# Odd raw queries copied at the end of ScalarE's turn; another order of work from the last pair to the feed-forward

## What was changed

ScalarE's `odd_queries` moves from behind `states` to the end of the turn. The last pair's state product comes after 6 chunk transposes in place of 12, the copies on ScalarE and VectorE and the scan follow that order, and both groups of logits come behind all chunks. The c transposes use four PSUM banks in place of two. `Gq_hi`, `Gq_lo` and the c copies come ahead of the casts of w_out, two of which (in place of four) are made before the feed-forward; the rest follow one per step. The first wait of ScalarE is for a count of 2 in place of 1.

```diff
@@ -543,18 +543,17 @@
             for n in range(4):
                 x_back(n)
             intra(NP - 1)
-            for n in range(4, 12):
+            for n in range(4, 6):
                 x_back(n)
             inter(NP - 1)
-            for n in range(12, 18):
+            for n in range(6, 24):
+                if n == 18:
+                    pe.wait_ge(y_ev, 4 * NP)
                 x_back(n)
             pe.wait_ge(consts_ld, 32)
-            pe.wait_ge(y_ev, 4 * NP)
             logits(0)
-            for n in range(18, 24):
-                x_back(n)
+            logits(1)
             logits_back(0)
-            logits(1)
             logits_back(1)
 
             for m in range(NCH // 4):
@@ -617,16 +616,16 @@
             def c_back(m):
 
                 pe.wait_ge(cst_done, 6)
-                if m >= 2:
-                    pe.wait_ge(cT_dve if m % 2 else cT_act, m // 2)
+                if m >= 4:
+                    pe.wait_ge(cT_dve if m % 2 else cT_act, 1)
                 for x in range(4):
-                    mm = pe.transpose(ps[:, 4 + m % 2, x * P:(x + 1) * P], cst[:, 4 * m + x, :, :].rearrange("p a s -> p (a s)"), id_sb[:])
+                    mm = pe.transpose(ps[:, 4 + m % 4, x * P:(x + 1) * P], cst[:, 4 * m + x, :, :].rearrange("p a s -> p (a s)"), id_sb[:])
                 mm.then_inc(cT_mm, 1)
 
             slots_back(0)
+            slots_back(1)
             c_back(0)
             c_back(1)
-            slots_back(1)
 
             pe.wait_ge(sT_ready, 8)
             pe.wait_ge(wi_ld, 16)
@@ -786,8 +785,6 @@
                     odd_keys(E)
                 if has_p:
                     states(last)
-                if has_n:
-                    odd_queries(N)
                 if has_l:
                     spread_decay(L, par)
                     scores_on(L, par)
@@ -797,8 +794,10 @@
                     last_scores(L)
                     even_queries(L)
                     keys_out(L)
-
-            act.wait_ge(setup_pool, 1)
+                if has_n:
+                    odd_queries(N)
+
+            act.wait_ge(setup_pool, 2)
             odd_queries(0)
             body(-1, 1, has_p=False, has_l=False)
             body(0, 0, has_p=False)
@@ -816,15 +815,13 @@
                 b, x = 2 * m // 6, 2 * m % 6
                 nc.scalar.copy(xT[:, b, :, x * P:(x + 1) * P], ps[:, (2 * m) % 4, 0:3 * P].rearrange("p (c t) -> p c t", c=3)).then_inc(xt_act, 1)
 
-            for m in range(6):
+            for m in range(3):
                 x_back(m)
             outputs(NP - 1)
-            for m in range(6, 9):
+            for m in range(3, 12):
                 x_back(m)
             act.wait_ge(lt_mm, 1)
             nc.scalar.copy(LT_sb[:, 0, :], ps[:, AUX, 0:LB]).then_inc(lt_act, 1)
-            for m in range(9, 12):
-                x_back(m)
             for g in range(2):
                 act.wait_ge(l_mm, g + 1)
                 if g:
@@ -852,7 +849,7 @@
             def c_back(m):
 
                 act.wait_ge(cT_mm, m + 1)
-                nc.scalar.copy(cT[:, m * 512:(m + 1) * 512], ps[:, 4, :]).then_inc(cT_act, 1)
+                nc.scalar.copy(cT[:, m * 512:(m + 1) * 512], ps[:, 4 + m % 4, :]).then_inc(cT_act, 1)
 
             def w_part(f):
 
@@ -862,12 +859,12 @@
 
             c_back(0)
             act.wait_ge(cst_done, 6)
-            for f in range(4):
-                w_part(f)
             act.wait_ge(gq_mm, 1)
             nc.scalar.copy(Gq_hi[:], ps[:, 0, :]).then_inc(gq_hi, 1)
             c_back(2)
+            w_part(0)
             c_back(4)
+            w_part(1)
 
             def G_columns(j):
                 act.wait_ge(g_mm, j + 1)
@@ -890,8 +887,8 @@
                     if not (first and f < 4):
                         act.wait_ge(acc_mm, n * FT + (f - 3))
                     nc.scalar.copy(ghi[:, f % 4, :], g_sb[:, f % 2, :]).then_inc(ghi_done, 1)
-                    if first and f < FT - 4:
-                        w_part(f + 4)
+                    if first and f < FT - 2:
+                        w_part(f + 2)
                     if f == 0 and not first:
                         rows_out(n)
 
@@ -1108,15 +1105,14 @@
                 b, x = (2 * m + 1) // 6, (2 * m + 1) % 6
                 nc.vector.tensor_copy(xT[:, b, :, x * P:(x + 1) * P], ps[:, (2 * m + 1) % 4, 0:3 * P].rearrange("p (c t) -> p c t", c=3)).then_inc(xt_dve, 1)
 
-            for m in range(2):
+            x_back(0)
+            scan(NP - 1)
+            for m in range(1, 12):
                 x_back(m)
-            scan(NP - 1)
-            for m in range(2, 12):
-                x_back(m)
+            dve.wait_ge(lt_mm, 2)
+            nc.vector.tensor_copy(LT_sb[:, 1, :], ps[:, AUX + 1, 0:LB]).then_inc(lt_dve, 1)
             dve.wait_ge(l_act, 1)
             nc.vector.tensor_reduce(dsum4[:, 0, :], L_sb[:, 0:12, :].rearrange("p c s -> p s c"), AX_X, ALU.max).then_inc(half_max, 1)
-            dve.wait_ge(lt_mm, 2)
-            nc.vector.tensor_copy(LT_sb[:, 1, :], ps[:, AUX + 1, 0:LB]).then_inc(lt_dve, 1)
             dve.wait_ge(l_mm, 2)
             nc.vector.tensor_reduce(dsum4[:, 1, :], ps[:, 7, 0:3 * P].rearrange("p (c s) -> p s c", s=NSLOT), AX_X, ALU.max).then_inc(half_max, 1)
             dve.wait_ge(half_max, 2)
@@ -1187,16 +1183,16 @@
             def c_back(m):
 
                 dve.wait_ge(cT_mm, m + 1)
-                nc.vector.tensor_copy(cT[:, m * 512:(m + 1) * 512], ps[:, 5, :]).then_inc(cT_dve, 1)
+                nc.vector.tensor_copy(cT[:, m * 512:(m + 1) * 512], ps[:, 4 + m % 4, :]).then_inc(cT_dve, 1)
 
             c_back(1)
             dve.wait_ge(so_mm, 2)
-            w_rest(0)
-            w_rest(1)
             dve.wait_ge(gq_hi, 1)
             nc.vector.tensor_tensor(Gq_lo[:], ps[:, 0, :], Gq_hi[:].bitcast(F32), ALU.subtract).then_inc(gq_lo, 1)
             c_back(3)
             c_back(5)
+            w_rest(0)
+            w_rest(1)
             for j in (1, 3):
                 dve.wait_ge(g_mm, j + 1)
                 nc.vector.tensor_copy(G[:, j * 512:(j + 1) * 512], ps[:, j, :]).then_inc(g_dve, 1)
```

## What the kernel has to compute

```python
for t in range(S):                                   # S = 768, per head, D = 48
    state = alpha[:, :, t, :, None] * state + np.einsum('bhd,bhe->bhde', k[:, :, t], v[:, :, t])
    y[:, :, t] = np.einsum('bhd,bhde->bhe', q[:, :, t], state)
x = y.transpose(0, 2, 1, 3).reshape(3072, 384)
logits = x @ phi                                     # 32 slots
d = softmax of logits over the tokens                # slot_input = d.T @ x, per expert relu(. @ w1) @ w2
c = softmax of logits over the slots
x = c @ slot_out
h = x @ w_in                                         # 384 x 2048
out = where(h > 0, h, exp(min(h, 0)) - 1) @ w_out    # 2048 x 384
```

## The kernel as it stood

| what | value |
|---|---|
| time, median of 3 runs | 541.16 us (540.26 to 541.62) |
| the profiled execution: its own time, its span | 539.88 us, 537.9 us |
| PE busy | 462.6 us (86%) |
| DVE busy | 382.0 us (71%) |
| ACT busy | 263.4 us (49%) |
| ACT's `QK<-qr` copy (16 times) | 8.8 us busy, 89.3 us idle ahead of it, 82.0 of them for the DMA into `qr` |
| chain that ended last, by engine | PE 59%, issue 16%, DMA 11%, ACT 5%, DVE 4% |
| chain, by line | `DMA qr<-in_q` 8%, `DMA wo_sb<-in_moe_w_out` 3% |
| mean granted TensorE clock | 0.892 of full speed |
| the same from 180 to 194 us; 350 to 538 us | 0.74; 1.00 |
| DMA, GB/s in the six slices from 228.6 us on (13.4 us each) | 96, 292, 380, 373, 400, 206 |

### One profiled run, no edit

The page is one execution under the profiler, slowest core; times in us unless marked ns, Lnnn a source line. Parts: engine busy times, 40 slices in busy tenths (PEclk is TensorE's granted clock), DMA queues, the critical chain, the costliest instruction groups (busy, mean ns, idle before and its releaser), DMA issues.

```text
span 537.9 us, 20519 instructions
## 1 busy us (share of the span) xinstructions
PE 462.6 (86%) x8612; PEld 417.0 (78%) x8612; DVE 382.0 (71%) x637; ACT 263.4 (49%) x493; POOL 60.9 (11%) x98
## 2 busy tenths in 40 slices
PE   2688776788777879879799699999999999999996
PEld 2677666777776778767334399999999999999996
DVE  5777776787777786744633699787777877777872
ACT  1145555555555445755202566554544544544541
POOL 0321222333332332000000000000000000000000
PEclk9996877777777775779899989999999999999999
DMA  7544444555555554238999500010100100100101
GB/s 156 150 118 105 100 109 105 118 127 127 127 127 127 127 128 122 66 96 292 380 373 400 206 0 1 7 54 1 59 0 0 58 0 0 58 0 1 58 1 58
DMA packets 50002, 55.73 MB, mean 104 GB/s; under 512 B 28336, under 2 KB 41904, under 8 KB 49584
## 3 DMA queue, kind: packets, MB, share of 16 engines
q1 hardware_dynamic: 49968, 55.29, 35.4%
HBM read 50.56 MB, written 4.72 MB: 103 GB/s over the span
## 4 chain that ended last, share of the span: by engine, by line
PE 59%; issue 16%; DMA 11%; ACT 5%; DVE 4%; SPq 3%; POOL 1%; DVEq 0%; POOLq 0%; ACTq 0%
PE ps L661 13%; PE ps L662 13%; PE ps L663 12%; DMA qr<-in_q 8%; PE ps L371 7%; PE ps L644 4%; SPq L274 3%; DMA wo_sb<-in_moe_w_out 3%; PE ps L449 2%; PE ps L437 2%; PE ps L585 2%; DVE QK L922 2%; ACT sc_out L725 1%; ACT decay L769 1%; PE ps L569 1%
## 5 line engine op out<-in xcount | busy, mean ns | idle before, releaser
L661 PE MATMUL ps<-whi,ghi 128*128 128x384 f32 x384 | 129.7, 338 | 2.2 <-DVE glo L1227 2.2
L662 PE MATMUL ps<-wlo,ghi 128*128 128x384 f32 x384 | 129.6, 337 | 0.0
L663 PE MATMUL ps<-whi,glo 128*128 128x384 f32 x384 | 128.7, 335 | 0.0
L922 DVE TENSOR_TENSOR QK<-QK,T 128x768 f32<-128x768 f32 (+1 forms) x80 | 73.7, 922 | 39.4 <-ACT qf L749 17.7
L881 ACT ACTIVATE e_sb<-ps 128x512 f32<-128x512 f32 x96 | 57.5, 600 | 89.9 <-PE ps L644 89.9
L371 PE MATMUL ps<-QK 48*64 48x64 f32 (+2 forms) x3072 | 74.6, 261 | 18.7 <-DVE sc L933 13.3
L371 PEld LDWEIGHTS ps<-QK 48*64 48x64 f32 (+1 forms) x3072 | 67.3, 172 | 26.8 <-issue 24.9
L661 PEld LDWEIGHTS ps<-whi,ghi 128*128 128x128 f32 x384 | 72.5, 189 | 3.6 <-issue 3.4
L662 PEld LDWEIGHTS ps<-wlo,ghi 128*128 128x128 f32 x384 | 72.5, 189 | 3.6
L663 PEld LDWEIGHTS ps<-whi,glo 128*128 128x128 f32 x384 | 72.5, 189 | 0.0
L1215 DVE SCALAR_TENSOR_TENSOR g_sb<-ps,e_sb 128x512 f32<-128x512 f32 x96 | 66.4, 692 | 3.3
(11 more groups left out here) (116 smaller groups left out, 571.8 us busy)
## 6 DMA issues: line engine op xcount, KB each, us to landing
w1a<-in_moe_w SPq DMA_DIRECT2D x16, 512.0 KB, 5.0
al<-in_alpha SPq DMA_DIRECT2D x32, 144.0 KB, 2.8
qr<-in_q SPq DMA_DIRECT2D x32, 144.0 KB, 3.7
kr<-in_k SPq DMA_DIRECT2D x32, 144.0 KB, 3.1
v_sb<-in_v SPq DMA_DIRECT2D x64, 72.0 KB
w2a<-in_moe_w SPq DMA_DIRECT2D x4, 1152.0 KB, 13.4
w2b<-in_moe_w SPq DMA_DIRECT2D x3, 1536.0 KB, 15.3
out_y<-o_sb SPq DMA_DIRECT2D x6, 768.0 KB, 3.5
```

The lines of the kernel that those rows point to most:

```text
L661: pe.matmul(ps[:, a, 0:DM], g_h, whi[:, f, :], start=(f == 0), stop=False)
L662: pe.matmul(ps[:, a, 0:DM], g_h, wlo[:, f, :], start=False, stop=False)
L663: mm = pe.matmul(ps[:, a, 0:DM], g_l, whi[:, f, :], start=False, stop=(f == FT - 1))
L922: return nc.vector.tensor_tensor(out_, a, b, ALU.mult)
```

## Expected

The prediction took the loop to be bound by the round trip between engines, with no engine full. From 541.2 us it took 18 us for the loop and 3 us for the rest: 520 us, between 511 and 531 us.

## On the chip

Change in run time: -6.1%.

| | before | after |
|---|---|---|
| time, median | 541.13 us (540.26 to 541.62) | 508.67 us (506.32 to 514.11) |
| ratio, 95% interval | | 0.9387 (0.9348 to 0.9427) |
| the profiled execution: its own time, its span | 539.88, 537.9 us | 507.83, 505.9 us |
| PE, DVE, ACT busy | 86, 71, 49% | 88, 75, 53% |
| mean granted TensorE clock of the span | 0.892 | 0.934 |

The kernel is 32.5 us faster, 11 us beyond the 520 us that were predicted and outside the range. The last two rows of the table say where: 31.3 of the 32.0 us that the span lost are gone when the last pair's keys are copied (this copy starts at 239.54 us before, 208.28 after), and 0.7 us come later. The ratio is taken over fast runs and leaves out the slow one of 514.11 us, which the median includes.

A forecast was written before the change was run, and what follows sets the result against it.

The forecast's parts named there:

- Who waits for whom: In the loop, outputs and the keys' transposes wait behind ScalarE's query copy; moved, outputs starts 2.0 us sooner.
- The gain of a turn: In the loop, moving the query copy saves 1.3 us in each of about 14 turns, 18 us.
- the floor: Loop turn without the query copy, 217.62 to 229.84, 12.2 us long, taken as where the gain stops.
- The copy in series: At the end of ScalarE's loop turn, the moved query copy adds 0.55 us in series.
- The shading: Loop gain per turn cut from 1.5 to 1.3 us, for TensorE's partly higher clock and inter ending late.
- Behind the loop: After the loop, state product 1 to 2 us sooner and casts off the path to Gq_hi, together about 3 us.
- The 1.75 us of casts: Ahead of the feed-forward, casts that waited for w_out leave the path to Gq_hi; 1 us of it taken.
- The rival: In the loop, outputs bound by TensorE at its lower clock: each turn only gains 0.55 us, 546 us; chance of slower 0.03.

## Afterwards

### Why the prediction found the cause and missed the size

**What made the kernel faster.** ScalarE copied the odd queries of the next pair near the head of its turn and stood for their transfer (82.0 us of idle time in the whole kernel before). `outputs`, which empties the banks that the keys' transposes need, started 1.0 to 4.1 us late behind it, 2.4 us on average, in the 13 turns in which it happened. With that copy alone moved to the end of the turn, the kernel took 511.3 us against 541.7, which is 30.4 of the whole change's 32.5 us. When `outputs` was made 1.5 us late again, with no wait for the transfer ahead of it, the kernel went from 508.7 to 529.0 us.

**Who waits for whom: right.** The forecast said that `outputs` would start as soon as TensorE has the state products, that no work of the turn needs the copied queries, and that a gain of far over 0.3% follows. After the change `outputs` starts 0.03 to 0.04 us behind those products in every turn of the loop. The Trainium skill states the premise in "PSUM — Partial Sum Buffer", section "Engine vs sequencer instructions": "ScalarE/VectorE/GpSimdE queues are strict FIFO". The trace agrees: before, the decay and score copies, ready earlier, came only after the query copy at 184.14.

**The gain of a turn: this is the step that failed.** The forecast took 1.3 us for each of about 14 turns, 18 us. Measured are 2.5 us in each of 12 turns (14.37 to 11.84), 30.3 us. It had come from a turn without the copy, 12.2 us long, to which 0.55 us were added back for the copy in its new place, and the gain of 1.5 us that this left was shaded to 1.3. What the runs say of the three parts:

- *The clock, at which the floor fails.* The turn that served as the floor ran at a mean clock of 0.78 (217.62 to 229.84 us), and the sum has no term for a change of the clock in the loop. With less idle time in the turn it rose from 0.75 to 0.86. Five of the 12 new turns, at 0.73 to 0.79, take 12.7 to 12.8 us, what the floor gave (12.2 + 0.55 = 12.8); the other seven, at 0.94 to 1.00, take 10.9 to 11.7. The mean is 11.84. Counted in this order, about 19.5 of the 30.3 us in 12 turns come from the new place of the copy at the old clock (14.37 - 12.75) and about 11 us from the clock (12.75 - 11.84). That the clock makes the second part is shown by six idle products per turn in the new kernel, put where TensorE waits: the clock went to 1.00, all 12 turns took 11.0 to 11.4 us, and the time fell further, to 498.9 us. The clock alone would not have done it: with twelve idle products per turn and the copy in its old place, five turns at a clock of 1.00 took 13.7 to 14.9 us. The Trainium skill puts it in this way in "TensorE: Matmul & The Clock Gate", Part 1: "the default state is throttled, and activity releases the throttle". The runs agree: the clock rose when idle time was taken out or filled (0.75 to 0.86 and 1.00) and fell to 0.78 when `outputs` was made late again.
- *The copy in series, about right.* The forecast charged 0.55 us per turn, 7.7 us in all. With the copy reduced to a stub of 0.21 us in place of 0.57, the time changed by 1.7 us (507.0 against 508.7), within the spread, but the turns at full clock went from 11.1 to 11.2 us down to 10.6 to 10.9 in four of five: in most turns what the copy loses, the turn loses. Two turns at a clock of 0.50, which took 13.6 and 14.8 us, hid this in the sum.
- *The shading.* It was made because the floor had TensorE partly at its higher clock and because `inter` (the state products) may end late. It went the wrong way; the gain at the lower clock alone was 1.6 us.

**Behind the loop: 3 us forecast, 0.7 us in the trace.** The new order there, without the loop's move, took 539.6 us against 541.7, ratio 0.9967 (0.9925 to 1.0008), so this part isn't resolved by times. In one trace each of three kernels with the old order and five with the new, the stretch from the last keys' copy to the end is 1.3 us shorter on average with the new order. By landmarks of the two traces: from the last keys' copy to the subtraction of the maxima 22.64 became 22.25 us, 0.4 us where 1 to 2 were forecast; from there to the slot inputs 7.54 became 8.56, as TensorE was at a lower clock there (0.60 against 0.77 of full) and busy for 1.0 us more; to the cast of `Gq_hi` 31.16 became 30.33; to the first product of the feed-forward 8.38 became 7.53; the rest is 0.3 us longer. The 1.75 us of casts did leave the path to `Gq_hi` as forecast, but it moved up by only 0.8 us, since it then waited for TensorE:

```profile
269.42 0.58 ACT L863 CAST Gq_hi<-ps 128x512 fp32r<-128x512 f32 x1 [2.59 <-PE ps L634]
```

**The rival.** The forecast gave 546 us if TensorE at its lower clock already bound `outputs`. In no turn of the new kernel does `outputs` start later than 0.1 us behind the state products, and each of the 12 turns is shorter than the same turn before by at least 1 us; this way was never close.

What stays open: whether the kernel with late outputs stops at 529 and not at 541 us only because `outputs` was 1.5 us late in it and 2.4 us before, which the lengths of the turns fit (60% of the growth for 61% of the lateness), or also because the transfer costs something of its own; and whether the part behind the loop is worth 0.7 or 2 us.

### What to carry to other kernels

Look, at the head of an engine's in-order turn, for work of the next item that waits on a transfer: here a copy of 0.55 us and the wait ahead of it made unrelated work start 2.4 us late on average, and its place cost 30 us. When a change takes idle time out of a loop around TensorE, price the new turn at both levels of the clock: a floor read from a turn at the lower one is too high. If a gap remains, a few products that nobody reads may be worth it (6 to 10 us here), but only if they still fit in the gap at the lower clock; where they took 5.1 us in a gap of 2.4 the kernel was 1.6% slower.

### What the runs showed of the hardware

Three kernels of nearly the same work settled at three clocks in the loop: 0.75 with a wait of 2.0 us on average ahead of the keys' transposes in each turn, 0.86 without it but with a wait of 1.2 us on average ahead of `round2` (products that need VectorE's pick first), 1.00 with this one filled. At 0.86 the clock isn't steady but alternates from turn to turn (0.73, then 1.00), which makes turns of 12.76 and 11.11 us from one list of instructions. A share of busy time hides this: TensorE is busy for 88% of the slow turn and 77% of the fast one, because its products take longer in the first. The work behind the loop met another clock too, 0.60 in place of 0.77 while the slots were mixed, and took 1.0 us more with no change to its code.
